# A two-way split of the output weights: eight tiles on ScalarE and VectorE instead of one pass on GpSimd, with their product two steps earlier

## The diff under test

Two instructions on POOL, one copy and one subtraction over 128x4096 each, go. In their place ACT copies eight tiles of 128x512 to the high part, two a step in steps 2 to 5, after its hidden rows, and DVE subtracts eight tiles for the low part, one a step in steps 3 to 6 and two a step in 7 and 8, after its hidden rows and its copies of the step before. PE waits for the tiles one by one in the first tile of the product. LAG goes from 8 to 6: w3 is first turned in step 5, not 7, each quarter of the product comes two steps earlier, and the steps behind the last bias rows are two, not four.

```diff
-    LAG = 8
+    LAG = 6
+
+    HI_AT = {2: (0, 1), 3: (2, 3), 4: (4, 5), 5: (6, 7)}
+    LO_AT = {3: (0,), 4: (1,), 5: (2,), 6: (3,), 7: (4, 5), 8: (6, 7)}
...
-            pool.wait_ge(wo_in, 16)
-            pool.tensor_copy(wout_hi[:, :, :], wout[:, :, :]).then_inc(wo_hi, 1)
-            pool.wait_ge(wo_hi, 1)
-            pool.tensor_tensor(wout_lo[:, :, :], wout[:, :, :], wout_hi[:, :, :].bitcast(F32), ALU.subtract).then_inc(wo_lo, 1)
...
                 if step < NM:
                     hidden(step)
+                for kt in HI_AT.get(step, ()):
+                    act.wait_ge(wo_in, 16)
+                    act.activation(wout_hi[:, kt, :], wout[:, kt, :], ACT.Copy).then_inc(wo_hi, 1)
...
                 if step <= NM:
                     place(step - 1)
+                for kt in LO_AT.get(step, ()):
+                    dve.wait_ge(wo_hi, kt + 1)
+                    dve.tensor_tensor(wout_lo[:, kt, :], wout[:, kt, :], wout_hi[:, kt, :].bitcast(F32), ALU.subtract).then_inc(wo_lo, 1)
...
                     pe.wait_ge(w3_lo, mt * 2 + 2)
-                    if mt == 0:
-                        pe.wait_ge(wo_hi, 1)
...
-                    if mt == 0 and z == 2 * KF:
-                        pe.wait_ge(wo_lo, 1)
+                    if mt == 0 and z < KF:
+                        pe.wait_ge(wo_hi, kt + 1)
+                    if mt == 0 and z >= 2 * KF:
+                        pe.wait_ge(wo_lo, kt + 1)
```

## The computation

```python
# attention, B, H, S, D = 4, 8, 576, 64
scores = (q @ k.transpose(0, 1, 3, 2)) / np.sqrt(D)
x = (np.log1p(np.abs(i - j)) / np.log1p(np.maximum(i, 1)))[..., None]
bias = np.maximum(x @ w1 + b1, 0.0) @ w2        # hidden 32, one value for each of 8 heads
attn = softmax(scores + bias.transpose(2, 0, 1)[None])
x = attn @ v                                    # to 2304 tokens x 512
# bilinear layer, d_ff = 1024
x = ((x @ moe_w1) * (x @ moe_w2)) @ moe_w3 @ moe_w_out
# then 8 experts, each token to the one its gate picks, d_ff = 1024
```

## Where the time went without the edit

| | before |
|---|---|
| time, median of 3 runs | 1049.57 us |
| profiled execution, its time | 1047.77 us |
| its span | 1045.9 us |
| busy over the span: PE, DVE, ACT, POOL | 91%, 46%, 43%, 30% |
| 0 to 13 us: PE, DVE, ACT, POOL busy | 4.29, 5.32, 6.04, 1.28 us |
| 13 to 26 us | 1.53, 13.00, 3.02, 12.46 us, granted clock 0.67 |
| 26 to 39 us | 9.18, 12.76, 9.30, 0.00 us, granted clock 0.80 |
| 39 to 52 us | 12.80, 8.95, 6.87, 0.00 us, granted clock 1.00 |
| 91 to 104 us | 13.00, 11.05, 9.40, 0.00 us, granted clock 1.00 |

### Its profile

One profiled execution on the slowest core, in us unless ns is written; L12 is line 12 of the kernel. 1 busy time (PEld: TensorE's weight loads), 2 busy tenths in 40 slices (PEclk: granted clock), 3 DMA queues, 4 the chain that ended last, 5 costly groups with the idle time before them and its releaser, 6 DMA issues. The chain is left out here.

```text
span 1045.9 us, 20652 instructions
## 1 busy us (share of the span) xinstructions
PE 954.3 (91%) x6821; PEld 756.3 (72%) x6822; DVE 482.9 (46%) x1085; ACT 445.2 (43%) x869; POOL 318.8 (30%) x361
## 2 busy tenths in 40 slices
PE   2899779999999998999999999999369999999996
PEld 0355556666666666989898989898358787888874
DVE  7878467777776775521212121211771515511123
ACT  3667266676676764412121212121342525522233
POOL 5000066666666663202020202011412212221221
PEclk8999889999999999999999999999689999999999
DMA  7442633534525222200000000040073514521111
GB/s 220 159 167 105 200 87 87 160 83 101 136 57 155 71 58 58 71 31 1 31 0 30 0 27 3 20 171 20 11 263 129 199 50 133 202 93 40 40 37 30
DMA packets 109796, 92.42 MB, mean 88 GB/s; under 512 B 66685, under 2 KB 84221, under 8 KB 109759
## 3 DMA queue, kind: packets, MB, share of 16 engines
q1 hardware_dynamic: 106238, 81.19, 25.3%
q0 software_dynamic: 3520, 10.75, 3.1%
HBM read 71.58 MB, written 21.12 MB: 89 GB/s over the span
## 5 line engine op out<-in xcount | busy, mean ns | idle before, releaser
L474 POOL TENSOR_TENSOR prob<-t,rinv 128x576 f32<-128x576 f32 x128 | 144.1, 1147 | 194.2 <-DVE rinv L584 165.5
L808 POOL TENSOR_TENSOR hlo<-prod,hhi 128x384 fp32r<-128x384 f32 x48 | 49.0, 1022 | 255.6 <-ACT hhi L827 255.6
L561 DVE CUSTOM_DVE_ANT_1 t<-psS,bias_t 128x576 f32<-128x576 f32 x144 | 104.8, 761 | 22.0 <-issue 8.5
L503 ACT ACTIVATE t<-t,tmin 128x576 f32<-128x576 f32 x144 | 110.4, 769 | 7.6 <-DVE tmin L561 6.3
L866 DVE TENSOR_TENSOR prod<-left,psS 128x384 f32<-128x384 f32 x48 | 26.6, 554 | 157.2 <-PE psS L919 157.2
L1279 DVE TENSOR_TENSOR htl<-psTO,hth 128x512 fp32r<-128x512 f32 x42 | 28.9, 691 | 145.8 <-ACT hth L1157 145.8
L630 PE MATMUL psS<-k,q 64*128 64x288 f32 x512 | 83.5, 446 | 6.6 <-DVE tmin L561 5.3
L919 PE MATMUL psS<-xhi,whi 128*128 128x384 f32 x384 | 83.2, 337 | 2.2 <-DVE xhi L853 2.2
L919 PE MATMUL psS<-xhi,wlo 128*128 128x384 f32 x384 | 82.9, 337 | 0.0
L919 PE MATMUL psS<-xlo,whi 128*128 128x384 f32 x384 | 82.0, 335 | 0.0
L692 PE MATMUL psTO<-pt,vraw 128*64 128x320 f32 (+1 forms) x512 | 76.0, 418 | 1.4 <-ACT xT L519 0.7
(11 more groups left out here) (187 smaller groups left out, 1915.2 us busy)
## 6 DMA issues: line engine op xcount, KB each, us to landing
xT<-in_moe_w SPq DMA_DIRECT2D x56, 512.0 KB, 5.7
bias_scratch<-bias_t SPq DMA_DIRECT2D x12, 886.5 KB, 3.8
qraw<-in_q SPq DMA_DIRECT2D x64, 128.0 KB, 2.3
bias_t<-bias_scratch SPq DMA_DIRECT2D x16, 288.0 KB, 2.7
x_scratch<-x SPq DMA_DIRECT2D x18, 256.0 KB, 2.0
kraw<-in_k SPq DMA_DIRECT2D x32, 128.0 KB, 2.2
vraw<-in_v SPq DMA_DIRECT2D x32, 128.0 KB, 2.3
bias_t<-bias_scratch SPq DMA_DIRECT2D x16, 256.0 KB, 3.7
```

Of the source, the lines that this page charges most:

```text
L474: pool.tensor_tensor(prob[:, w, e * S:(e + 1) * S], t[:, w, e, :], rinv[:, w, e:e + 1].broadcast_to([P, S]), ALU.mult).then_inc(normed, 1)
L503: act.activation(t[:, w, e, :], t[:, w, e, :], ACT.Exp, bias=tmin[:, w, e:e + 1], scale=-1.0, accum_out=rsum[:, w, e:e + 1]).then_inc(expe ...
L561: dve.tensor_tensor_reduce(out=t[:, w, e, :].rearrange("p (j a) -> p a j", a=2), in0=psS[:, e, :].rearrange("p (a j) -> p a j", a=2)[:, :, ...
L808: pool.tensor_tensor(hlo[:, f, :], prod[:, f % 2, :], hhi[:, f, :].bitcast(F32), ALU.subtract).then_inc(h_lo, 1)
```

## Measured

The kernel needs nearly the same time, 0.41% less.

The kernel after takes 1044.55 us (median of six runs, 1042.09 to 1045.83) against 1049.45 us for the kernel before, run beside it (six runs, 1047.31 to 1049.62). The ratio is 0.9959 with a 95% interval of 0.9945 to 0.9973: faster by 0.41%, or 4.3 us; the two medians are 4.9 us apart. The forecast was 1046.1 us, in a range of 1043.0 to 1048.6 us.

The account below looks back on a forecast made before the run. DVE and ACT set the pace in steps 2 to 8, PE from the first product on. Last bias rows come 8.8 - 5.0 = 3.8 us earlier, less tenths: 3.5; 1049.57 - 3.5 = 1046.1 us, range 1043.0 to 1048.6.

Parts of the forecast that it names:

- a pair of DVE instructions of 12.05 us: Two hidden rows on DVE, 14.0 to about 26 us, ending with POOL's pass; elsewhere such a pair takes about 1 us.
- The 11 us: First stage: some 11 us lost to POOL's traffic, gone with the split off POOL, but not all gained.
- The first product starts near 30.4 us: First stage: the first product starts near 30.4 us, not 39.2, after DVE's copies of step 7 wait for the first store.
- 3.8 us earlier, less a few tenths: Last bias rows: 8.8 - 5.0, some 3.8 us earlier, less tenths for DVE's doubled tiles in steps 7 and 8: 3.5 us.
- Two more steps hold bias rows and a quarter, 5 us in all: After the first product: two more steps hold bias rows and a product quarter, costing about 2.5 us each, 5 us in all.
- give nothing more by themselves: Stage end: steps cut off gain nothing; last rows, store, 7.4 us of bias loads, then attention move only with last bias rows.
- The later stages stay as they are: Stages behind the changed one, which acts in the first 124 us: no change claimed.

## Review

### Why the prediction was right, and where its sum was off

The forecast was 1046.1 us, 3.5 us below before, by taking POOL's split away from beside DVE. The kernel measured 1044.55 us against 1049.45 us, a ratio of 0.9959 (0.9945 to 0.9973), 4.3 us. The direction, the range and the cause held; the terms were not all of the right size.

**The main cause is POOL's pass over the output weights, which held VectorE for 11 us.** The prediction read this from a pair of DVE instructions of 12.05 us that ended with POOL's. It is shown by taking away and by putting back. Without the pass the pair takes 1.01 us. With the pass put back on top of the new kernel, its result read by nobody, the pair takes 12.16 us, attention starts 8 to 9 us later and the kernel takes 1053.8 us instead of 1044.1 to 1044.6; the ratio to the old kernel is then 1.0057 instead of 0.9959. With the split moved and the product left in its old step the kernel took 1044.2 us, a ratio of 0.9969 (0.9954 to 0.9984). By the ratios that is three quarters of the gain, and the intervals don't tell it from all of it.

The 11 us are not gained whole, as was forecast: the split is now work of ScalarE and VectorE, and the first product comes 7.3 to 8.5 us earlier.

What DVE does matters, too. While POOL copied, from 13.3 us on, DVE's copies out of PSUM ran at their usual 0.24 and 0.50 us; the two instructions with their input and output in SBUF were held, in both kernels the first one for 3.1 to 3.2 us, until POOL's copy ended, and the second for 9.0 us, until POOL's subtraction ended. No copy out of PSUM ran beside POOL's subtraction, so nothing is shown for that. The Trainium skill, page "SBUF — State Buffer", section "Who interferes with whom", says that GpSimd shares one pair of SBUF ports with VectorE, that a `tensor_scalar` which runs on both port pairs contends for it, and that the other then "fully blocks". The trace agrees: 12.16 us beside POOL, 1.01 us without, and no delay for the copies from PSUM. The same section of the Trainium skill has a subtraction with two SBUF inputs contend with a GpSimd instruction that reads SBUF. No run here puts one of DVE's subtractions of SBUF tiles beside POOL's pass.

**"The first product starts near 30.4 us": it did, at 30.7 and 31.9 us** in two traces. The DVE chain ahead of it was as laid out, with a wait for the first store of 2.0 and 3.3 us.

**"3.8 us earlier, less a few tenths" was the mis-sized term.** The last bias rows came at 108.5 and 109.1 us against 110.1, 111.5 and 111.6 us in three traces of the kernel before: 2.2 us by the means, not 3.5. The forecast took the pace behind the first product from a trace in which it ran at the upper clock: 70.9 us from the first product to the last bias rows, and with 5 us for two more steps some 76 us. The new kernel took 77.9 and 77.3 us. PE is idle for 4.9 to 6.2 us before the first product, the first quarter takes 2.93 us instead of 1.66 at the lower clock, and it takes 2.1 us longer to the second quarter. That is enough for the whole excess. The other two traces of the old kernel pay part of this as well (72.4 us each; that quarter takes 2.61 and 1.81 us), which the one trace behind the forecast did not show.

**"Two more steps hold bias rows and a quarter, 5 us in all", and the steps cut off at the end "give nothing more by themselves": right.** With the split moved and the product left in step 8, 72.2 us pass from the first product to the last bias rows, and 77.3 and 77.9 us with it in step 6: the two steps cost 5.1 to 5.7 us. From the last bias rows to attention it is 14.3 to 14.5 us in all ten traces, whether two or four steps stand behind them. The earlier product alone, with POOL's split left in place, gave a ratio of 1.0009 (1.0000 to 1.0018) and attention at 127.6 us. With the split moved and the product in step 8, the last bias rows came at 106.8 us, 1.7 to 2.3 us ahead of the full change, and attention at 121.3 us. So inside the stage the earlier product gives back some 40 to 55% of the 4.2 us that the split gains there (111.0 to 106.8 us). In the time of the whole kernel this loss can't be resolved: the two ratios, 0.9969 and 0.9959, have overlapping intervals.

**"The later stages stay as they are" is not what the traces show.** Of the 4.7 us between the mean spans of three traces before and two after, 2.1 lie in the changed stage and 2.6 behind it, where no instruction was changed. The differences in the first pair of traces fall where the granted clock differs (0.82 and 0.91 from 124 to 160 us, 0.93 and 1.00 from 400 to 425 us). Part of that is chance of the execution: a second trace of the new kernel had the low stretch near 410 us again. That PE's idle time before attention sets it was tried and not borne out: with PE kept busy up to attention the new kernel stayed at 1044.6 us, and the old one had a ratio of 0.9997 (0.9985 to 1.0010), which leaves room for 1.6 us at most. Whether a systematic part remains, and by what, is open. The traces are too few: over ten traces of all kernels the time behind attention's start varies by 2.7 to 3.8 us among like ones, and with all of them the 2.6 us shrink to 1.7.

The forecast's total came out close because an overrated term in the stage (3.5 us for 2.1) and a missing one behind it (some 2.6 us) offset each other. That part of the agreement is luck.

### What to carry to other kernels

When an instruction of VectorE takes many times its usual length, look at what GpSimd does from its start to its end; a long GpSimd pass over SBUF should not lie beside VectorE work on the critical chain, and eight small pieces on ScalarE and VectorE (4.6 and 5.3 us busy) cost less than the 11 us stall. Where a chain of bias rows, store and load issue sets the end of a stage, pulling other work forward into its steps can lengthen it, even if the engine's own tail gets shorter: by 1.7 to 2.3 us here, too little to be seen in the time of the whole kernel. Before a difference of some 0.1 to 0.3% is put down to a stage, take two or three traces of each kernel: one of three here was some 1.5 us short in the very stage in question.

### What the runs showed of the hardware

TensorE's clock makes like executions differ more than had been expected. Three traces of one kernel had attention start at 124.3, 125.8 and 126.0 us; the first product, which starts at 39.1 to 39.2 us in all of them, ran wholly at the upper level in one and partly at the lower one in the others. Keeping PE busy for 7.4 us before attention moved attention's first matmuls to the upper level (nine in 0.49 us instead of 0.76), but the granted clock from 124 to 160 us stayed at 0.86, since low stretches then came inside attention. The Trainium skill, page "TensorE: Matmul & The Clock Gate", section "What's actually happening", says that the place of the changes depends on where the first matmul lands and so varies. These traces agree that it varies from run to run; what sets it they don't show.

VectorE was held by one instruction of GpSimd at a time. In the kernel before, the first of its two instructions ended at 17.1 us, just behind GpSimd's copy (13.23 to 16.83 us), 0.1 us after which GpSimd's subtraction began; the second, started at 17.04 us, took 9.03 us and ended just behind the subtraction (25.8 us). The pair's 12.05 us in one line of the profile hide this.
